# Spatial product by seven half-depth products, the fused weight's product behind it, and a flat memory plan

### What is the reference?

```python
x = local_and_block_attention(q, k, v)              # [2, 768, 512]
h = relu(x @ moe_w_in)
u, v = h[..., :512], h[..., 512:]
v_n = (v - mean(v)) / sqrt(var(v) + 1e-6)           # over the 512 features
v_s = einsum('ts,bsd->btd', w_spatial, v_n) + b_spatial[None, :, None]
y = (u * v_s) @ moe_w_out
h2 = relu(y @ moe2_w_in)
gate = sigmoid(conv3_over_tokens(h2, conv_w))
out = (h2 * gate) @ moe2_w_out
```

### What does the change do?

- The spatial product runs as the gate product does: per batch and per half of 256 v columns (a unit of 128 + 128 features), seven products over half the depth (3 chunks of 128 in place of 6) in two PSUM banks. v's four sums (`vS`) and the spatial weight's four differences (`wsT_raw`) are made by VectorE.
- Its order on TensorE is now ahead of W. The spatial weight is loaded whole when attention has ended, W's inputs when two of the four spatial units are done, the output weights when all four are.
- The high parts of v and of W's inputs move from GpSimd to ScalarE; the low parts are divided anew.
- SBUF is one space with every tensor at an offset of its own; the staging ring is gone.
- Gate units 0 and 1 have three banks each; their order of products differs.

```diff
-        for b in range(B):
-            seq += [("s", b, f, n) for f in range(FC) for n in range(2)]
...
-            for n in range(len(items)):
-                load_item(n)
-            sp.wait_ge(ring_done, done_count(("u", 1, FC - 1, 1)))
+            sp.wait_ge(pv_done, NG)
+            for c in range(SC6):
+                sp.dma_start(ws_raw[:, c, :], wsT_in[c * 128:(c + 1) * 128, :]).then_inc(ws_in[c // 3], 16)
...
+            sp.wait_ge(s_done, s_product(1, "P3"))
+            for c in range(KC // 2):
+                sp.dma_start(wo_raw[:, 2 * c:2 * c + 2, :].rearrange("p j m -> p (j m)"), woT_in[c]).then_inc(wo_in[c], 16)
+            for c in range(KC):
+                sp.dma_start(w2_raw[:, c, :], w_in2[c * 128:(c + 1) * 128, :]).then_inc(w2_in[c], 16)
+            sp.wait_ge(s_done, s_product(3, "P3"))
+            sp.wait_ge(s_sum, s_summed(3, "c12"))
...
                 for _ in range(wi_at.get(i, 0)):
                     split_wi(*wi_parts.pop(0))
-                if i >= 22:
-                    split_part(*wo_parts.pop(0))
-            for x in wo_parts:
-                split_part(*x)
-            pool.wait_ge(pv_done, NG)
-            for c in range(KC):
-                for part in range(3):
-                    split_part(("w2", c), part)
...
-                g.tensor_copy(vn_h[b][:, m, :], vraw[b][:, m, :]).then_inc(vnh_ready, 1)
...
+            for n in range(7):
+                v_low_half(0, n)
+            for o in WS_POOL:
+                ws_low_half(o)
+            for n in range(7):
+                v_low_half(1, n)
+            for c in range(KC // 2):
+                pool.wait_ge(wh_ready, c + 1)
+                pair = slice(2 * c, 2 * c + 2)
+                g.tensor_tensor(out=woT_l[:, pair, :], in0=wo_raw[:, pair, :], in1=woT_h[:, pair, :].bitcast(fp32),
+                                op=ALU.subtract).then_inc(wl_ready, 1)
+            for c in range(KC):
+                pool.wait_ge(wh_ready, KC // 2 + c + 1)
+                g.tensor_tensor(out=w2_l[:, c, :], in0=w2_raw[:, c, :], in1=w2_h[:, c, :].bitcast(fp32),
+                                op=ALU.subtract).then_inc(wl_ready, 1)
...
+            for t in range(SC6):
+                v_stats(t)
+            v_means(0)
+            for n in range(4):
+                v_less(0, n)
+            for t in range(SC6, SC6 + 4):
+                v_stats(t)
+            for n in range(4):
+                ws_less(n)
+            v_stats(SC6 + 4)
+            v_stats(SC6 + 5)
+            for n in range(len(WS_DVE)):
+                ws_low(n)
+            v_means(1)
             dve.wait_ge(b_in, 16)
...
+            def s_unit(u, less, first):
+                s_add(u, "tb1")
+                s_add(u, "tb0")
+                s_add(u, "a16")
+                s_add(u, "c11")
+                less(first)
+                s_add(u, "a167")
+                s_gate(u, "c11")
+                less(first + 1)
+                s_add(u, "c22")
+                s_add(u, "c21")
+                s_gate(u, "c22")
+                s_add(u, "c12")
+                s_gate(u, "c21")
+                s_gate(u, "c12")
+
+            v_less(1, 0)
+            v_less(1, 1)
+            s_unit(0, lambda n: v_less(1, n), 2)
+            s_unit(1, lambda n: None, 0)
+            s_unit(2, b0_less, 0)
+            s_unit(3, b0_less, 2)
+
+            for n in range(len(B0_ORDER)):
+                b0_low(n)
+            for n in range(4):
+                b1_less(n)
+            w21(2)
+            b1_low(0)
+            b1_low(1)
+            b1_low(2)
+            w21(5)
+            a_less(0)
+            a_low_half(0)
+            a_low_half(1)
+            a_low_half(2)
+            a_less(1)
...
+            def s_in(u, name):
+                b, q = divmod(u, 2)
+                n = names.index(name)
+                _, _, lo, ro, start = PRODUCTS[n]
+                if u == 0:
+                    pe.wait_ge(*((wsl_dve, WS_DVE.index(ro) + 1) if ro in WS_DVE else (wsl_pool, WS_POOL.index(ro) + 1)))
+                if q == 0:
+                    pe.wait_ge(vnl_ready, len(V_LOW) * b + V_LOW.index(lo) + 1)
+                if name == "P1":
+                    pe.wait_ge(*before_s[2 * u])
+                elif name == "P6":
+                    pe.wait_ge(*before_s[2 * u + 1])
+                elif name == "P2":
+                    pe.wait_ge(st_taken, u + 1)
+                else:
+                    pe.wait_ge(s_sum, s_summed(u, {"P7": "a16", "P5": "c11", "P4": "a167", "P3": "c22"}[name]))
+                col = slice(q * 128, (q + 1) * 128)
+                bk = bank[2 * u + (0 if name in ("P1", "P2", "P5", "P3") else 1)]
+                three(bk[:, 0:HS], range(3),
+                      [lambda c: v_high(b, lo)[:, c, col], lambda c: v_low(b, lo)[:, c, col]],
+                      [lambda c: w_high(ro)[:, c, :], lambda c: w_low(ro)[:, c, :]],
+                      start=start, more=not start).then_inc(s_done, 1)
...
             gate_in(0, "P1")
             gate_in(0, "P6")
-            gate_in(0, "P2")
+            gate_in(1, "P1")
             gate_in(0, "P7")
-            gate_in(1, "P1")
             gate_in(0, "P5")
             gate_in(0, "P4")
             gate_in(1, "P6")
+            gate_in(0, "P2")
             gate_in(0, "P3")
-            gate_in(1, "P2")
             gate_in(1, "P7")
             gate_in(1, "P5")
             gate_in(1, "P4")
+            gate_in(1, "P2")
             gate_in(1, "P3")
```

More of the change, by code:

```diff
@@ L72, in sem, with in_space @@
             return ctx.enter_context(nc.semaphore(name))
-        def overlay(name, *lives):
-            found, most = [], 0
-            for life in lives:
+        def in_space(size, *lives):
+            found = {}
+            for offset, tensors in lives:
                 with ExitStack() as st:
[L79 to L85, removed]
-            return found
@@ L88, in attention_mixer_program @@
[L88 to L100, removed]
@@ L142, in attention_mixer_program @@
[L142 to L145, removed]
+                    if offset:
+                        st.enter_context(nc.sbuf_tensor("to_" + tensors[0][0], [128, offset], u8))
+                    used = offset
+                    for n, shape, dt in tensors:
+                        found[n] = st.enter_context(nc.sbuf_tensor(n, shape, dt))
+                        used += (int(np.prod(shape[1:])) * 4 + 31) // 32 * 32
@@ new lines, in attention_mixer_program @@
+        vw, vs_s, vsum, ks, vT, vT_sums = (mem[n] for n in ("vw", "vs_s", "vsum", "ks", "vT", "vT_sums"))
+        qT, P, pT, mask, asel, psel, kT = (mem[n] for n in ("qT", "P", "pT", "mask", "asel", "psel", "kT"))
+        wi_h, wi_l, wi_most, wi_last = (mem[n] for n in ("wi_h", "wi_l", "wi_most", "wi_last"))
+        ws_raw, ws_l, wsT_raw, wsT_l, ws_h, wsT4_raw, wsT4_l, b_bc = (
+            mem[n] for n in ("ws_raw", "ws_l", "wsT_raw", "wsT_l", "ws_h", "wsT4_raw", "wsT4_l", "b_bc"))
+        st, stb, s16, s167 = (mem[n] for n in ("st", "stb", "s16", "s167"))
@@ new lines, in attention_mixer_program @@
+        w2_raw, w2_l, w2_h, wo_raw, woT_l, woT_h = (mem[n] for n in ("w2_raw", "w2_l", "w2_h", "wo_raw", "woT_l", "woT_h"))
+        A_raw, A_l, A_h, S2_l, T0_raw, T0_l, T1_raw, T1_l, T1_raw1, T1_l1 = (
+            mem[n] for n in ("A_raw", "A_l", "A_h", "S2_l", "T0_raw", "T0_l", "T1_raw", "T1_l", "T1_raw1", "T1_l1"))
+        t1, a16, a167, hg_h, hg_l, cbuf, hbuf = (mem[n] for n in ("t1", "a16", "a167", "hg_h", "hg_l", "cbuf", "hbuf"))
+        x_h, x_l = [mem["x0_h"], mem["x1_h"]], [mem["x0_l"], mem["x1_l"]]
@@ L150, in attention_mixer_program @@
-        wo2_h = {c: r for c, r in zip(WO2_ORDER, (wo2_hb[:, 0, :], wo2_hb[:, 1, :], wo2_ha[:, 0, :], wo2_ha[:, 1, :]))}
+        wo2_raw = {c: mem[f"wo2r{n}"][:, :] for n, c in enumerate(WO2_ORDER)}
+        wo2_l = {c: mem[f"wo2l{n}"][:, :] for n, c in enumerate(WO2_ORDER)}
+        wo2_h = {c: mem[f"wo2h{n}"][:, :] for n, c in enumerate(WO2_ORDER)}
         A11, A12, A22, S1, S2, S3, S4 = range(7)
@@ L155, in attention_mixer_program @@
         high_in = {B11: 0, T2: 1, B21: 2, T3: 3, T1: 4, T4: 5, B22: 6}
+        A_low = {o: S2_l[:, :, :] if o == S2 else A_l[:, o, :, :] for o in (A11, A12, A22, S1, S2, S3, S4)}
         def b_raw(b, o):
@@ L172, in b_high, with v_at, v_raw, v_low @@
             if b == 0:
[L173 to L176, removed]
+                at = high_in[o]
+                return mem["B0_ha"][:, at, :, :] if at < 4 else mem["B0_hb"][:, at - 4, :, :]
+            if o in (B11, B21, B22, T2, T3):
+                return mem[{B11: "B11_h", B21: "B21_h", B22: "B22_h", T2: "T2_h", T3: "T3_h"}[o]][:, :, :]
+            return gl[0][:, B12, :, :] if o == T1 else b_high(0, B21)
+        def v_at(o):
+            return slice(3, 6) if o in (A12, A22) else slice(0, 3)
+        def v_raw(b, o):
+            if o >= S1:
+                return vS_raw[b][:, o - S1, :, :]
```

(270 more changed lines are left out.)

400 lines of the change are left out of this document (160 added, 240 removed).

### What does the profiler show before the change?

The page is one execution under the profiler, slowest core; times in us unless marked ns, Lnnn a source line. Parts: engine busy times, 40 slices in busy tenths (PEclk is TensorE's granted clock), DMA queues, the critical chain, the costliest instruction groups (busy, mean ns, idle before and its releaser), DMA issues.

```text
span 332.7 us, 7022 instructions
## 1 busy us (share of the span) xinstructions
PE 323.5 (97%) x2788; PEld 291.2 (88%) x2788; DVE 223.5 (67%) x523; ACT 166.8 (50%) x409; POOL 125.9 (38%) x131
## 2 busy tenths in 40 slices
PE   6889999999999999999999999999999999999995
PEld 6767887888998899889999999989898989999884
DVE  5769788463129980354586885899997677857662
ACT  3778887755233232444701703677736355536532
POOL 7557787956529999402996000000000000000000
PEclk9999999999999999999999999999999999999999
DMA  7867787600403200163000000000000003100005
GB/s 246 233 193 236 256 265 234 224 3 2 126 2 110 95 2 0 49 215 149 31 2 1 2 1 0 2 0 0 2 0 0 2 0 126 66 0 1 3 0 189
DMA packets 9313, 25.50 MB, mean 77 GB/s; under 512 B 1216, under 2 KB 1216, under 8 KB 9280
## 3 DMA queue, kind: packets, MB, share of 16 engines
q1 hardware_dynamic: 9280, 25.05, 23.1%
HBM read 21.90 MB, written 3.15 MB: 75 GB/s over the span
## 4 chain that ended last, share of the span: by engine, by line
PE 91%; DMA 6%; SPq 1%; ACT 1%; issue 1%; DVE 1%; DVEq 0%
PE bank L1156 27%; PE bank L1158 26%; PE bank L1157 26%; PE bank L1147 4%; PE bank L1134 3%; PE bank L1114 3%; DMA qT<-in_q 2%; DMA vw<-in_vw 2%; PE bank L1124 1%; PE bank L1209 1%; DMA kT<-in_k 1%; DMA out<-obuf_most 1%; ACT P L621 0%; PE bank L1214 0%; DVE obuf_most L981 0%
## 5 line engine op out<-in xcount | busy, mean ns | idle before, releaser
L621 ACT ACTIVATE P<-P,nmax 128x120 f32<-128x120 f32 x96 | 36.7, 384 | 16.5 <-DVE nmax L872 16.5
L1157 PE MATMUL bank<-wo2l,hg_h 128*128 128x512 f32 x96 | 37.7, 392 | 0.0
L1005 DVE SCALAR_TENSOR_TENSOR cbuf<-hbuf,cw,cbuf 128x768 f32<-128x768 f32 x32 | 32.5, 1015 | 7.6 <-ACT cbuf L710 7.3
L1156 PE MATMUL bank<-B_h,A_h 128*128 128x384 f32 x104 | 35.1, 338 | 0.0
L1158 PE MATMUL bank<-B_h,A_l 128*128 128x384 f32 x104 | 35.0, 336 | 0.0
L1158 PE MATMUL bank<-wsT_h,vn_l 128*128 128x384 f32 x96 | 32.1, 334 | 0.0
L1156 PE MATMUL bank<-wsT_h,vn_h 128*128 128x384 f32 x96 | 32.1, 334 | 0.0
L1157 PE MATMUL bank<-wsT_l,vn_h 128*128 128x384 f32 x96 | 32.1, 334 | 0.0
L537 POOL TENSOR_TENSOR P<-P,rinv 128x480 f32<-128x480 f32 x24 | 23.6, 986 | 17.9 <-DVE rinv L860 17.6
L872 DVE CUSTOM_DVE_ANT_0 P<-bank,mask 128x120 f32<-128x120 f32 x96 | 21.3, 278 | 8.7 <-PE bank L1124 8.4
L563 POOL TENSOR_TENSOR A_l<-A_raw,A_h 128x1024 fp32r<-128x1024 f32 x7 | 18.1, 2628 | 19.5 <-DVE A_raw L912 19.5
(11 more groups left out here) (150 smaller groups left out, 882.2 us busy)
## 6 DMA issues: line engine op xcount, KB each, us to landing
vw<-in_vw SPq DMA_DIRECT2D x16, 288.0 KB, 4.2
kT<-in_k SPq DMA_DIRECT2D x8, 384.0 KB, 5.5
qT<-in_q SPq DMA_DIRECT2D x8, 384.0 KB, 4.3
stage<-in_wsT SPq DMA_DIRECT2D x6, 384.0 KB, 3.0
out<-obuf_most SPq DMA_DIRECT2D x9, 256.0 KB, 2.1
stage<-in_w SPq DMA_DIRECT2D x4, 512.0 KB, 3.5
wo2r<-in_wo SPq DMA_DIRECT2D x4, 512.0 KB, 5.5
wi_most<-in_w_in SPq DMA_DIRECT2D x3, 512.0 KB, 6.1
```

Of the source, the lines that this page charges most:

```text
L621: a.activation(P[:, i % NP_, j, :], P[:, i % NP_, j, :], ACT.Exp, bias=nmax[:, c:c + 1], scale=-1.0, accum_out=rsum[:, c, 0:1]).then_inc(e ...
L1005: vv.scalar_tensor_tensor(out=c, in0=h[:, t:t + S], scalar=cw[:, t * GC + gc:t * GC + gc + 1], in1=c, op0=ALU.mult, op1=ALU.add).then_inc( ...
L1156: t_.matmul(dst, lhs[0](c), rhs[0](c), start=first, stop=False, skip_group_check=more)
L1157: t_.matmul(dst, lhs[0](c), rhs[1](c), start=False, stop=False, skip_group_check=more)
```

### How fast was the old version?

| | before |
|---|---|
| time, median of 3 | 333.5 us |
| the profiled execution: time / span | 334.47 / 332.7 us |
| granted TensorE clock | 1.00 |
| PE / PEld busy | 323.5 (97%) / 291.2 (88%) us |
| DVE / ACT / POOL busy | 223.5 / 166.8 / 125.9 us |
| chain that ended last | PE 91%, DMA 6% |

### Faster or slower?

Run time went up by 8.0%.

The kernel takes 360.87 us (median of 4, 360.2 to 361.52) against 333.76 us for the kernel before on the same chip: a ratio of 1.0799, 95% interval 1.0763 to 1.0836. The forecast was 330.3 us.

The account below looks back on a forecast made before the run. TensorE was taken to bound the kernel from the second batch's products to the end. 333.5 us less 6.2 of matmuls plus 3 of waits gave 330.3 us, 327.6 to 335.5 in 8 of 10 cases.

Parts of the forecast that it names:

- What bounds the kernel, and the 6.2 us: Spatial product: TensorE bounds it without gaps; 36 of 288 matmuls of 173 ns go, 6.2 us, the gain's ceiling.
- VectorE's added work before the stage: Ahead of the spatial product: VectorE's four sums, four differences and five low parts take some 18 us, free from 124 us.
- VectorE would reach the first unit's sums near 136 us: First spatial unit: VectorE arrives as TensorE wants the first bank back, a wait of about 1 us.
- normalizing fall from 1.33 to 0.64 us a tile: Before the spatial product: without GpSimd's fused-weight subtractions, normalizing speeds up and the first six tiles lose about 4 us.
- That VectorE keeps up in the four units, 8.6 us of work for 10.9: Spatial units: VectorE has 8.6 us of work against TensorE's 10.9, so it keeps up.
- GpSimd's low parts of W's inputs end with the spatial product, 0 to 1 us: End of spatial product: GpSimd's six low parts, 2.63 us each, end near 177 us, costing 0 to 1 us.
- The gate product's start, 1.5 us: Gate product's start: VectorE and ScalarE each have over 20 us of work under TensorE's 21.8, adding 1.5 us of waits.
- The way to the other side, 337 us: Normalizing stays 1.33 us; TensorE waits 6 us at first unit, 3 to 4 at gate product; slower overall given 0.20.

### Why was the prediction wrong?

**The main cause.** The kernel became 27 us slower because VectorE's operations with two SBUF operands and GpSimd's operations take turns, and TensorE now waits for VectorE's results. A VectorE operation that reads two SBUF operands first waits out GpSimd's running subtraction. The change brings 30 of them (eight sums of v, four differences and five low parts of the spatial weight, eight sums of a kept product and the bias, five low parts of A), while eight low parts go. Twelve of the 30 were stretched beside GpSimd: seven on the spatial weight, two sums with the bias and three on A. Operations that both kernels have were stretched as well: products with u lasted up to 2.3 us where 0.55 is the least, and two sums for the gate product 2.9 and 3.1 where 0.95 is. Of VectorE's 46 us of added busy time 37 are such stretch: it falls from 269.4 to 232.3 us when GpSimd's work is cut. The nine on the spatial weight took 24.5 us where 12 would do; VectorE finished the second batch's normalizing at 141.4 us instead of 130.6, and TensorE waited 21.1 us in all for VectorE's results. With GpSimd's 28 subtractions cut to 16 columns each and as many matmuls as before the cut, the changed kernel took 330.03 us, 0.9846 of the kernel before (0.9794 to 0.9899). The account of the 27.1 us closes, as an estimate: 6.2 us of matmuls saved, 21.1 us of waits added, and 12 us for a granted clock of 0.966 in place of 1.00 over 358.5 us. The last two are not independent: with TensorE kept busy so that its clock stayed at 1.00, only 5.0 us came back.

The Trainium skill states this in "SBUF — State Buffer", section "Who interferes with whom": a VectorE instruction with two SBUF inputs contends with a GpSimd instruction that reads SBUF, and one with at most one SBUF input outside the two-port modes does not. The runs agree on both: sums of 384 columns with two SBUF operands took 2.12 us beside a subtraction, those with one operand in PSUM 0.56. The same page, in "SBUF: two separate sides", calls the shared pair "an **exclusive lock**, not a bandwidth split"; a pair of operations of 1.85 and 1.35 us alone took 2.95 us together, 0.25 less than their sum.

**What bounds the kernel, and the 6.2 us.** That TensorE's matmuls follow each other without a gap before, and that 36 of 288 go, held. With GpSimd cut the spatial product took 43.7 us (133.5 to 177.2), which is 252 matmuls at 173 ns, against 49.9 before.

**VectorE's added work before the stage: the step that failed.** Four sums of v, four differences and five low parts of the spatial weight were costed at 0.95 us for 768 columns and so 1.4 for 1152, 18 us in all (the terms add up to 16.4), taken from stretches of the kernel before in which GpSimd was idle. Alone they do take that (1.33 to 1.39 us for 1152). Beside GpSimd the nine operations of 1152 columns took up to 3.8 us each. That VectorE would reach the first unit's sums near 136 us was right for the kernel with GpSimd cut (135.8); in the changed kernel it was 143.3. The prediction knew of the hold-up, as it let normalizing fall from 1.33 to 0.64 us a tile, and that part came in even better (0.47). The 0.64 us that it read as a tile's time alone was not alone: in the trace of before that tile ran from 123.45 to 124.09 us, GpSimd copied until 123.82 and subtracted from 123.90. The prediction did not apply the hold-up to subtractions and sums. The trace of before had the evidence. VectorE's multiplications there, two SBUF operands of 384 columns, and its additions from a bank, while GpSimd subtracts without a pause from 156.3 us:

```profile
163.76 0.56 DVE L963 TENSOR_TENSOR gm<-bank,b_bc 128x384 f32<-128x384 f32 x1 [1.94 <-PE bank L1158]
164.35 2.51 DVE L970 TENSOR_TENSOR gm<-gm,uT 128x384 f32<-128x384 f32 x1
166.88 0.56 DVE L963 TENSOR_TENSOR gm<-bank,b_bc 128x384 f32<-128x384 f32 x1
167.47 2.06 DVE L970 TENSOR_TENSOR gm<-gm,uT 128x384 f32<-128x384 f32 x1
```

The next four took 1.61, 1.16, 0.71 and 0.56 us, so what such an operation pays is what is left of the subtraction that it meets. The shortest came when GpSimd had ended. There it cost nothing: those products needed no sum to go on, and TensorE had no wait from 60 to 245 us.

**That VectorE keeps up in the four units, 8.6 us of work for 10.9.** True with GpSimd cut (no wait in 43.7 us), false with it: 11.0 us of waits for sums and 5.0 for a low part. Four of a unit's seven products wait for a sum of VectorE's, so a delay that was harmless before is now on TensorE's path.

**GpSimd's low parts of W's inputs end with the spatial product, 0 to 1 us.** TensorE never waited for GpSimd. They cost through VectorE instead: the cut of only the 12 low parts from W's inputs on gave 344.45 us, about as much as the cut of the 16 before them (342.88). Their length alone was costed, not what they hold up.

**The gate product's start, 1.5 us.** It waited 5.1 us (2.3, 2.0 and 0.8) with GpSimd subtracting, 0.8 without.

**The way to the other side, 337 us.** This slower case named the right place, VectorE late at the first unit (it came at 143.3 us, named was 142), but only through normalizing, and with one wait of 6 us; the hold-up ran on to 235 us. It also left out the clock: after its wait of 5.0 us TensorE worked at a granted 0.51, the 1.2 GHz level, from 138.5 to 143 us. Keeping TensorE busy in its waits with 117 added matmuls, with the clock at 1.00, gave 355.91 us, so 5.0 of the 27 us come back with the clock. The Trainium skill ("TensorE: Matmul & The Clock Gate", "What's actually happening") says that the clock of an idle TensorE falls to 1.2 GHz; the trace agrees (0.51).

Not tried: the order of products in gate units 0 and 1 and their third bank by themselves, and W kept ahead of the spatial product. With GpSimd cut, all of them together left one wait of 0.8 us, at the gate product's start. That kernel's span was 4.0 us shorter than before (328.7 against 332.7) and not 6.2: the stages ahead of the spatial product ended 1.1 us later (133.5 against 132.4), and the part from the gate product on took 1.1 us longer (129.7 against 128.6), the 0.8 us included. That the forecast of 330.3 us lies so near the 330.03 us of this kernel says nothing for it, as that kernel leaves out work which the forecast counted.

### What carries over to other kernels?

Before moving work to VectorE, look up what GpSimd does in that stretch: an operation with two SBUF operands costs its own time plus what is left of the GpSimd operation that it meets. In a row of operations on both engines that is nearly the whole of it each time (2.95 us for 1.35 and 1.85), and GpSimd pays too. Look in the trace for one shape whose longest duration is several times its shortest; its shortest is the price only where GpSimd is idle. And a scheme that saves matmuls by making products wait for sums turns the other engines' slack into TensorE's waits: count that slack at the stretched durations.

### What did the runs show of the hardware?

- Turns, not sharing: VectorE 1.35 us and GpSimd 1.85 us alone, 2.95 us for one of each together. Short VectorE operations suffer most: 0.55 us became 2.12, the length of one subtraction.
- GpSimd's one-operand copies hold VectorE's two-operand operations up too, for a shorter time: 1152 columns on VectorE went from 1.35 to 2.30 us beside copies of 1152 columns, to 3.8 beside subtractions of 1152, and to 2.6 to 3.0 beside subtractions of 768. With all 28 subtractions made copies the kernel took 331.58 us, 0.9904 of the kernel before (0.9868 to 0.994).
- VectorE operations with one operand in PSUM (0.56 us for 384 columns) and its statistics (0.66 to 0.69 us for 512) took the same with GpSimd busy.
- TensorE worked at the lower level after gaps of 5.4, 4.4 and 4.2 us (from the start of one matmul to that of the next), and behind two gaps of 2.7 and 2.3 us with six matmuls between them. With the clock kept at 1.00, 5.0 us came back of the 12 that a mean of 0.966 over 358.5 us suggests; that the rest stayed because VectorE set the pace there is argued, from the 4.6 us that TensorE still waited for it beside the added matmuls.
